# Attention scores from queries and keys split on GpSimd, instead of fp32 scores

**Profile.** How to read it: one execution, slowest core, us unless ns; L and a number is a source line. 1 busy time by engine, 2 the same in 40 slices (tenths; PEclk the granted TensorE clock), 3 DMA queues, 4 the chain that set the end, 5 groups by cost and what they waited for, 6 DMA issues and landing times. The chain is left out here.

```text
span 949.9 us, 17152 instructions
## 1 busy us (share of the span) xinstructions
PE 903.1 (95%) x5916; PEld 696.8 (73%) x5916; DVE 696.5 (73%) x1384; ACT 568.0 (60%) x902; POOL 183.3 (19%) x189
## 2 busy tenths in 40 slices
PE   5999999999999985999999999999879999999998
PEld 2666666666666664888888888888659889788796
DVE  5988789878978837999999999999437544445443
ACT  3766666666666643999899899899425122131130
POOL 2311113211211103122221212222105022040100
PEclk9999999999999986999999999999969999999999
DMA  4322322322321445125543455301060020110101
GB/s 120 89 70 57 90 67 59 107 70 57 107 63 52 129 162 211 34 59 194 188 177 125 140 208 215 120 32 41 0 220 1 23 77 1 63 38 7 44 1 51
DMA packets 42808, 84.72 MB, mean 89 GB/s; under 512 B 7212, under 2 KB 15660, under 8 KB 42480
## 3 DMA queue, kind: packets, MB, share of 16 engines
q1 hardware_dynamic: 37504, 71.98, 23.8%
q0 software_dynamic: 4080, 9.71, 3.0%
q10 hardware_dynamic: 1152, 2.10, 0.7%
HBM read 71.44 MB, written 15.99 MB: 92 GB/s over the span
## 5 line engine op out<-in xcount | busy, mean ns | idle before, releaser
L434 ACT COPY probs_t<-banks 128x512 f32<-128x512 f32 (+1 forms) x192 | 104.5, 559 | 80.8 <-PE banks L538 63.5
L676 DVE TENSOR_REDUCE max_tau<-banks 128x1 f32<-128x576 f32 x144 | 107.9, 749 | 36.0 <-PE banks L480 28.8
L1256 DVE TENSOR_TENSOR up_low<-w,up_high 128x1024 fp32r<-128x1024 f32 x100 | 119.0, 1223 | 10.3 <-ACT up_high L1161 7.8
L1260 DVE TENSOR_TENSOR down_low<-w,down_high 128x1024 fp32r<-128x1024 f32 x100 | 117.8, 1219 | 8.3 <-ACT down_high L1183 7.9
L388 ACT ACTIVATE w<-banks,max_tau 128x576 f32<-128x576 f32 x144 | 107.3, 745 | 24.7 <-DVE max_tau L676 23.7
L1183 ACT CAST down_high<-w 128x1024 fp32r x100 | 105.1, 1053 | 23.1 <-PE banks L1319 23.1
L1161 ACT CAST up_high<-w 128x1024 fp32r (+1 forms) x100 | 104.0, 1052 | 12.3 <-PE banks L1319 11.6
L569 PE MATMUL banks<-probs_t,v_pair 128*64 128x144 f32 x1280 | 91.9, 291 | 0.7 <-ACT probs_t L434 0.7
L1317 PE MATMUL banks<-down_high,hidden_t_high 128*128 128x512 f32 x200 | 83.3, 416 | 1.3 <-ACT y_slot L1195 1.3
L1317 PE MATMUL banks<-up_high,x_slot_t_high 128*128 128x512 f32 x200 | 81.6, 408 | 2.5 <-DVE x_slot_t_low L1264 2.5
L569 PEld LDWEIGHTS banks<-probs_t,v_pair 128*64 128x64 f32 x1280 | 75.6, 137 | 11.0 <-issue 9.7
(11 more groups left out here) (231 smaller groups left out, 1982.9 us busy)
## 6 DMA issues: line engine op xcount, KB each, us to landing
w<-in_w SPq DMA_DIRECT2D x16, 2048.0 KB, 9.0
w<-in_q SPq DMA_DIRECT2D x32, 288.0 KB, 4.2
v_pair<-in_v SPq DMA_DIRECT2D x16, 256.0 KB, 2.7
x_rows_dram<-w SPq DMA_DIRECT2D x4, 1024.0 KB, 4.5
out<-y SPq DMA_DIRECT2D x8, 512.0 KB, 2.8
w<-in_k SPq DMA_DIRECT2D x8, 432.0 KB, 5.7
k_buf<-in_k SPq DMA_DIRECT2D x8, 432.0 KB, 4.9
y<-y_rows_dram SPq DMA_DIRECT2D x3, 1024.0 KB, 5.6
```

The source lines that it names most:

```text
L434: nc.scalar.copy(out, src).then_inc(evacuated, 1)
L676: nc.vector.tensor_reduce(max_tau[:, n % 4, 0:1], scores(n), AX_XY, ALU.max, negate=True).then_inc(maxed, 1)
L1256: nc.vector.tensor_tensor(up_parts[1][j][:], raw_up(e, j), up_parts[0][j][:].bitcast(F32), ALU.subtract).then_inc(up_low, 1)
L1260: nc.vector.tensor_tensor(down_parts[1][j][:], raw_down(e, j), down_parts[0][j][:].bitcast(F32), ALU.subtract).then_inc(down_low, 1)
```

**Starting point.**

| what | value |
|---|---|
| median of 3 runs | 949.86 us (949.56 to 951.84) |
| the profiled execution: time, span | 951.61 us, 949.9 us |
| mean granted clock of TensorE | 0.977 |
| PE busy | 903.1 us (95%) |
| PEld busy | 696.8 us (73%) |
| DVE busy | 696.5 us (73%) |
| ACT busy | 568.0 us (60%) |
| POOL busy | 183.3 us (19%) |

**Task.**

```python
# q, k, v: (4 batches, 8 heads, 576 rows, 64 columns)
scores = scale * np.matmul(q, k.transpose(0, 1, 3, 2))       # scale = 1/8
thresh = np.max(scores, axis=-1, keepdims=True) - tau
scores = np.where(scores >= thresh, scores, -1000000000.0)
scores = scores - np.max(scores, axis=-1, keepdims=True)
attn = np.exp(scores)
attn = attn / (np.sum(attn, axis=-1, keepdims=True) + 1e-09)
attn_out = np.matmul(attn, v)
x = attn_out.transpose(0, 2, 1, 3).reshape(B, S, H * D)
x = moe(x, ...)       # argmax routing over 8 experts, sticky along the sequence
out = gated_mlp(x, ...)
```

**Modification.** Keys are loaded twice, on rows 0 to 63 and on rows 64 to 127, in the same layout as the queries. Keys are split as k_high (fp32r, a rounded fp32) plus k_low, queries as q_high on rows 0 to 63 and q_low on rows 64 to 127. A main unit's scores are two products per half of the keys: the stacked queries by k_high and by k_low. For pairs 1 to 15 the splits are done on GpSimd and the queries' scaling on ScalarE; for pair 0, head by head, VectorE splits and ScalarE scales and casts. The tail unit stays in fp32 and is computed from the unsplit tiles, in five products in place of four. The split tiles lie in buffers of the last layer's weights, which are filled later.

```diff
-KEYS = 3
+TAIL_KEYS = (((0, 0, 0, HALF), (1, 0, TAIL, HALF)),
+             ((0, 0, HALF, HALF), (1, 0, TAIL + HALF, HALF - TAIL), (1, HALF - TAIL, 0, TAIL)))
...
-    q_buf = [within(w2, (SLOTS_S + 2 * i) * S, 2, S) for i in range(2)]
+    q_in = [within(w2, (SLOTS_S + 2 * i) * S, 2, S) for i in range(2)]
+    k_in = [within(w2, (SLOTS_S + 4) * S, 2, S), sb("k_in1", [P, 2, S])[:]]
+    q_split = [within(dense["high"], 2 * S * i, 2, S) for i in range(2)]
+    k_high = [within(dense["low"], 2 * S * i, 2, S) for i in range(2)]
+    k_low = [within(dense[part], 4 * S, 2, S) for part in ("high", "low")]
...
     # sync: load_qk(pair)
             for half in range(2):
-                sp.dma_start(q_buf[par][DH * half:DH * half + DH, :, :], q_dram[pair]).then_inc(q_loaded[par], 16)
-            sp.dma_start(k_buf[par], k_dram[pair]).then_inc(k_loaded[par], 16)
+                sp.dma_start(k_in[par][DH * half:DH * half + DH, :, :], k_dram[pair]).then_inc(k_loaded[par], 16)
+            for half in range(2):
+                sp.dma_start(q_in[par][DH * half:DH * half + DH, :, :], q_dram[pair]).then_inc(q_loaded[par], 16)
+
+        def load_first_qk(head):
+            for half in range(2):
+                own = slice(DH * half, DH * half + DH)
+                sp.dma_start(q_in[0][own, head, :], q_dram[0, :, head, :]).then_inc(first_q[head], 16)
+                sp.dma_start(k_in[0][own, head, :], k_dram[0, :, head, :]).then_inc(first_k[head], 16)
...
     # gpsimd
-        def scale_q(pair):
-            par = pair % 2
-            pool.wait_ge(q_loaded[par], 32 * (pair // 2) + 32)
-            pool.wait_ge(q_ready, pair)
-            nc.gpsimd.tensor_scalar(q_buf[par], q_buf[par], float(DH) ** -0.5, None, ALU.mult).then_inc(q_ready, 1)
+        def cast_k(pair):
+            pool.wait_ge(k_loaded[pair % 2], 32 * ((pair + 1) // 2))
+            if pair > 1:
+                pool.wait_ge(scored, W * (pair - 1))
+            pool.wait_ge(k_cast, pair + 1)
+            nc.gpsimd.tensor_copy(k_high[pair % 2], k_in[pair % 2]).then_inc(k_cast, 1)
+
+        def low_k(pair):
+            pool.wait_ge(k_cast, pair + 2)
+            pool.wait_ge(k_ready, pair + 1)
+            nc.gpsimd.tensor_tensor(k_low[pair % 2], k_in[pair % 2], k_high[pair % 2].bitcast(F32), ALU.subtract).then_inc(k_ready, 1)
+
+        def split_q(pair):
+            pool.wait_ge(q_scaled, pair + 2)
+            pool.wait_ge(q_cast, pair + 1)
+            nc.gpsimd.tensor_copy(q_split[pair % 2], q_in[pair % 2]).then_inc(q_cast, 1)
+            pool.wait_ge(q_cast, pair + 2)
+            pool.wait_ge(q_ready, pair + 1)
+            low = q_split[pair % 2][DH:P]
+            nc.gpsimd.tensor_tensor(low, q_in[pair % 2][DH:P], low.bitcast(F32), ALU.subtract).then_inc(q_ready, 1)
+            pool.wait_ge(q_ready, pair + 2)
...
         for pair in range(ALL_PAIRS):
+            if pair + 1 < ALL_PAIRS:
+                cast_k(pair + 1)
             if pair > 0:
                 spread(pair - 1)
             if pair + 1 < ALL_PAIRS:
-                scale_q(pair + 1)
+                low_k(pair + 1)
+                split_q(pair + 1)
...
     # scalar
+        def scale_q(pair):
+            act.wait_ge(q_loaded[pair % 2], 32 * ((pair + 1) // 2))
+            nc.scalar.mul(q_in[pair % 2], q_in[pair % 2], float(DH) ** -0.5).then_inc(q_scaled, 1)
+
+        for head in range(2):
+            act.wait_ge(first_q[head], 32)
+            nc.scalar.mul(q_in[0][:, head, :], q_in[0][:, head, :], float(DH) ** -0.5).then_inc(q_scaled, 1)
+            act.wait_ge(q_scaled, head + 1)
+            nc.scalar.copy(q_split[0][:, head, :], q_in[0][:, head, :]).then_inc(q_cast, 1)
...
+            pair, w = unit_of(n)
+            if w == 1 and pair + 1 < ALL_PAIRS:
+                scale_q(pair + 1)
...
     # tensor: score(n)
             for half in range(2):
-                own = slice(DH * half, DH * half + DH)
+                cols = slice(HALF * half, HALF * half + HALF)
                 if w < W - 1:
-                    last = nc.tensor.matmul(ps_s[:, n % SLOTS_S, half, 0:HALF], q_buf[par][own, h, P * t:P * t + P], k_buf[par][own, h, :],
-                                            start=True, stop=True)
+                    nc.tensor.matmul(ps_s[:, n % SLOTS_S, half, 0:HALF], q_split[par][:, h, P * t:P * t + P], k_high[par][:, h, cols], start=True, stop=False)
+                    last = nc.tensor.matmul(ps_s[:, n % SLOTS_S, half, 0:HALF], q_split[par][:, h, P * t:P * t + P], k_low[par][:, h, cols], start=False, stop=True)
                 else:
-                    for head in range(2):
-                        last = nc.tensor.matmul(ps_s[DH * head:DH * head + DH, n % SLOTS_S, half, 0:HALF], q_buf[par][own, head, FULL * P:S],
-                                                k_buf[par][own, 2 * head, :], start=True, stop=True)
+                    own = slice(DH * half, DH * half + DH)
+                    for head, at, key, size in TAIL_KEYS[half]:
+                        last = nc.tensor.matmul(ps_s[DH * head:DH * head + DH, n % SLOTS_S, half, at:at + size], q_in[par][own, head, FULL * P:S],
+                                                k_in[par][own, head, key:key + size], start=True, stop=True)
...
     # vector, in place of one scaling of the first pair's queries
-        dve.wait_ge(q_loaded[0], 32)
-        nc.vector.tensor_scalar(q_buf[0], q_buf[0], float(DH) ** -0.5, None, ALU.mult).then_inc(q_ready, 1)
+        for head in range(2):
+            dve.wait_ge(first_k[head], 32)
+            nc.vector.tensor_copy(k_high[0][:, head, :], k_in[0][:, head, :]).then_inc(k_cast, 1)
+            dve.wait_ge(k_cast, head + 1)
+            nc.vector.tensor_tensor(k_low[0][:, head, :], k_in[0][:, head, :], k_high[0][:, head, :].bitcast(F32), ALU.subtract).then_inc(k_ready, 1)
+            dve.wait_ge(q_cast, head + 1)
+            low = q_split[0][DH:P, head, :]
+            nc.vector.tensor_tensor(low, q_in[0][DH:P, head, :], low.bitcast(F32), ALU.subtract).then_inc(q_ready, 1)
```

More of the change, by code:

```diff
@@ L158, in attention @@
     expd = within(w2, 0, SLOTS_S, S)
-    q_buf = [within(w2, (SLOTS_S + 2 * i) * S, 2, S) for i in range(2)]
-    x_rows = within(w2, 8 * S, QT, D)
+    q_in = [within(w2, (SLOTS_S + 2 * i) * S, 2, S) for i in range(2)]
[3 more added lines that the diff above has]
+    k_low = [within(dense[part], 4 * S, 2, S) for part in ("high", "low")]
+    x_rows = within(w2, (SLOTS_S + 6) * S, QT, D)
     probs = [within(w1, 0, PROBS), sb("probs1", [P, PROBS])]
@@ L163, in attention @@
     v_pair = [sb(f"v_pair{i}", [P, QT, 2 * DH]) for i in range(2)]
-    k_buf = [within(w2, QT * D + 8 * S, KEYS, HALF), sb("k_buf1", [P, KEYS, HALF])[:]]
     inv_cols = sb("inv_cols", [P, QT, P])
@@ L233, in attention @@
     ps_r = banks[:, 2 * SLOTS_S:2 * SLOTS_S + 2, :]
+    first_q, first_k = [sem("first_q0"), sem("first_q1")], [sem("first_k0"), sem("first_k1")]
     q_loaded, k_loaded = [sem("q_loaded0"), sem("q_loaded1")], [sem("k_loaded0"), sem("k_loaded1")]
+    q_scaled, q_cast, k_cast, k_ready = sem("q_scaled"), sem("q_cast"), sem("k_cast"), sem("k_ready")
     tau_loaded, const_loaded = sem("tau_loaded"), sem("const_loaded")
@@ L294, in store_rows @@
             sp.dma_start(x_dram[b * S + FULL * P:b * S + S, :], x_rows[0:TAIL, FULL, :]).then_inc(rows_stored, 16)
-        load_qk(0)
+        load_first_qk(0)
+        load_first_qk(1)
         sp.dma_start(tau[:], io["tau"].to_broadcast([P, 1])).then_inc(tau_loaded, 16)
@@ L469, in score @@
             par = pair % 2
-            if w == 0:
-                pe.wait_ge(k_loaded[par], 16 * (pair // 2) + 16)
-                pe.wait_ge(q_ready, pair + 1)
+            if pair == 0 and w < 2:
+                pe.wait_ge(k_ready, w + 1)
+                pe.wait_ge(q_ready, w + 1)
+            elif w == 0:
+                pe.wait_ge(k_ready, pair + 2)
+                pe.wait_ge(q_ready, pair + 2)
             if n >= SLOTS_S:
@@ L1762 @@
     q_t = np.ascontiguousarray(np.transpose(q.reshape(B * PAIRS, 2, S, DH), (0, 3, 1, 2)))
-    k_t = np.transpose(k.reshape(B * PAIRS, 2, S, DH), (0, 1, 3, 2))
-    rolled = np.concatenate([k_t[:, 1, :, FULL * P:], k_t[:, 1, :, :FULL * P]], axis=-1)
-    k_three = np.stack([k_t[:, 0], rolled, k_t[:, 1]], axis=1).reshape(B * PAIRS, KEYS, DH, 2, HALF)
+    k_t = np.transpose(k.reshape(B * PAIRS, 2, S, DH), (0, 3, 1, 2))
+    rolled = np.concatenate([k_t[:, :, 1, FULL * P:], k_t[:, :, 1, :FULL * P]], axis=-1)
+    k_t = np.ascontiguousarray(np.stack([k_t[:, :, 0], rolled], axis=2))
     dense = np.zeros((P, DENSE), dtype=np.float32)
@@ L1775 @@
         "q": q_t,
-        "k": np.ascontiguousarray(np.transpose(k_three, (0, 3, 2, 1, 4))).reshape(B * PAIRS, P, KEYS, HALF),
+        "k": k_t,
         "v": np.ascontiguousarray(np.transpose(v, (0, 2, 1, 3))).reshape(B, S, D),
```

**After the run.** New time over old: 1.0142, so slower.

The changed kernel takes 964.25 us (median of 4 runs, 961.66 to 965.22) against 949.99 us for the kernel before on the same chip: ratio 1.0142, 95% interval 1.0118 to 1.0166. It is slower, by about 14 us. The profiled execution has a span of 961.9 us against 949.9 us.

What follows compares the result with a forecast made beforehand. TensorE was taken to bound the attention stretch: 19 us saved on main units, less 1.6 us (tail), 1 us (start) and 4 us (VectorE's lateness, ScalarE's hiccup), a gain of 12 us: 938 us, between 927 and 951.

Steps and rivals of the forecast that it cites:

- fits into a pair of some 20 us: GpSimd per pair: two casts of 1.4 to 3.1 us, two subtractions up to about 3 us each, fitting some 20 us.
- TensorE bounds the stretch, and a shorter product shortens each step: Attention's main units: score product 0.55 us instead of 0.69 us, saving about 0.15 us on 128 units, 19 us.
- The start gives 1 us back: Kernel start: more transfers, a cast and a subtraction ahead of the first product, costing 1 us.
- 4 us for VectorE's lateness and ScalarE's hiccup: Attention: VectorE sometimes late with three score slots, ScalarE's query scaling up to 1.5 us once a pair; 4 us for both.
- The tail unit gives 1.6 us back: Tail unit: five pieces in place of four, costing some 0.1 us on 16 units, 1.6 us.
- The way to the slower side: GpSimd subtractions of 6 us make TensorE wait 2 to 3 us on 15 pairs; near 965 us; slower: 0.14.

**Why the prediction was wrong.**

The forecast was 938 us, 12 us faster; the measured time is 964.25 us, 14 us slower.

**The main cause.** The step that failed is the one that priced GpSimd's new work at nothing, because it "fits into a pair of some 20 us". It does fit, but it holds up VectorE while it runs. The change gives GpSimd two subtractions of about 2.65 us and two casts of 1.15 us per pair of heads, and in the pairs in which the routing of a batch is woven in, they run beside VectorE's argmax, a chain of short dependent operations that stay in SBUF. Those stand still until GpSimd's operation is over: 0.20 us became 2.26 and 2.50 us. TensorE then waits 4.8 us for the mask and comes back with a granted clock of 0.59 in the mean over 3.5 us, so mostly at 1.2 in place of 2.4 GHz. Pairs 6, 10 and 14 (of 16), in which the argmax falls, grew by 14.4 us together, and pairs 7 and 11, with the rest of the routing, by 2.5 us; the start gave 5.3 us more, and against that stand 8.9 us gained in the eight pairs without such collisions (2 to 5, 8, 9, 12, 13) and 0.9 us in the last. Two runs show this from both sides: with the subtractions held back behind the argmax the changed kernel took 945.7 us and these three pairs 64.5 us in place of 82.8, and with six subtractions of which nobody waits for the result added to the kernel before, that one went from 949.48 to 963.18 us.

The Trainium skill, GPSIMD Engine Reference, section "Key points", has this as a rule: GpSimd shares its SBUF interfaces with VectorE, with contention for VectorE instructions in a two-port mode or with two SBUF inputs. The trace agrees for two inputs (2.26 us against 0.20 us), and agrees that the mask, which reads PSUM and SBUF, is spared (807 to 808 ns before and after). An addition with one SBUF input and 5 columns stood for 2.13 us as well; by the page's rule it would have to run in a two-port mode, and no row here shows the mode. The forecast had no term for any of it, although the kernel before already had a trace of it: the first two-input step of the argmax took 925 ns in each of three batches, in place of 201 ns, while the scaling ran on GpSimd. In pair 6:

```profile
121.90 0.93 DVE L744 TENSOR_TENSOR shifted<-logits,best 128x40 f32<-128x40 f32 x1
```

```profile
119.88 3.13 POOL L353 TENSOR_SCALAR w<-w 128x1152 f32<-128x1152 f32 x1
```

**"TensorE bounds the stretch, and a shorter product shortens each step": right in direction and size, in part by luck.** Pairs of heads without routing work woven in fell from 18.42 to 17.06 us, 0.17 us for each of 8 main units where 0.15 us had been forecast; over all eight pairs without such collisions it was 0.14 us. With the standstill out of the way the routing pairs show the same 1.3 us (22.78 to 21.46 us). But the product itself gained less than half of the forecast: it took 0.62 us and not 0.55 us, because its second instruction started 0.22 us after the first and only the others 0.13 to 0.14 us apart. The rest came from the turns around the score, which also took less time, and which the forecast did not have.

**"The start gives 1 us back": too small.** Pairs 0 and 1 together end 5.3 us later in these traces (49.02 against 43.74 us). Eight small loads in place of three push pair 1's loads back (its queries are issued at 11.43 us, before at 6.92 us), ScalarE stands 2.7 us on them in the middle of its exponentials, and VectorE and TensorE behind it. A second wait of 1.25 us, for pair 2's queries, left TensorE idle for 1.82 us and then at a granted clock of 0.60 for 4 us. Scaling pair 1's queries two units later alone gave 3.4 us by the medians and 2.2 us in the trace, which is not clear of the noise. With the whole start mended on top of the held subtractions (TensorE no longer waits for all constants ahead of the first score, pair 1's loads go ahead of three constants, its queries are scaled later) 945.7 us became 940.4 us; but the same mend without the later scaling took 3.5 us off the kernel before too (949.58 to 946.13 us), so only the rest belongs to the change.

**"4 us for VectorE's lateness and ScalarE's hiccup": too small, by less.** With subtractions held and the start mended, cutting ScalarE's scaling to 2 of 576 columns a head took the time from 940.4 to 933.9 us. The traces put 0.4 us of that in each pair without routing collisions, an estimated 6 us over 15 pairs. Done in two halves, with every subtraction out of VectorE's routing, the time fell from 935.98 to 931.89 us. The reading is that a single operation of 1.17 us is longer than the spare time of ScalarE in one step; pairs with the halves took the same 16.80 us as pairs with almost no scaling.

**"The tail unit gives 1.6 us back": nothing of it shows.** From its first product to the next item the tail unit took 0.65 us in both kernels (75.44 to 76.09 us before, 114.32 to 114.97 us after).

**The way to the slower side was named with nearly the right time (965 us) and the wrong mechanism: luck.** It had GpSimd's subtractions at 6 us each and TensorE waiting for late splits, 2 to 3 us in each of 15 pairs. Those 30 to 45 us on top of 938 us would give 968 to 983 us, so that even its own sum does not end at 965. The subtractions took 2.65 us, within the 3 us assumed, and the casts 1.15 us, under the 1.4 us; the splits were in time even when held back by 1.6 us more. What was late was VectorE, above all in three pairs of sixteen. The forecast asked whether GpSimd's new work fits into its own idle time, and not what else that work holds up while it runs.

**What to carry to other kernels.**

Work moved to an idle GpSimd was not free here even where nobody waited for it: price it by the VectorE operations in its shadow, above all chains of short operations with two SBUF inputs, and place it beside operations that read PSUM. A look at the longest duration of each short VectorE operation shows such collisions at once; the kernel before had three of them. A long operation put into a tightly stepped engine can cost by its length in one step and not by its average share; try it in pieces, which took a quiet pair from 17.06 to 16.80 us here. And compare a pair's time only with the granted clock beside it.

**What the runs showed of the hardware.**

- VectorE's TENSOR_TENSOR, SCALAR_TENSOR_TENSOR and TENSOR_TENSOR_SCAN with both inputs in SBUF stood for a running GpSimd operation, be it a subtraction (2.65 us), a cast (1.15 us) or a multiplication by a constant (3.13 us), and ended within 0.2 us of its end. A reduction over 40 SBUF columns did not (0.20 us while a subtraction ran). The mask with one input in PSUM did not either (807 ns). A one-input addition on 5 columns did (2.13 us), which had not been expected.
- GpSimd's own times did not suffer visibly: its subtraction took 2.65 us with and without VectorE's waiting operations beside it. On 64 rows it took as long as on 128 (2642 and 2655 ns for 1152 columns).
- After 4.8 us without work TensorE's granted clock was 0.59 in the mean of the next 3.5 us; its products of 288 columns then started 0.24 us apart, and 0.13 us at full clock. After a wait of 1.82 us it was 0.60 over 4 us in one trace, and after a wait of the same length 1.00 in another (18.7 and 17.1 us for pair 1).
